# Last layer with matrix and rest side by side in one 512-column matmul, and scores in 64x32 tiles

**Profiler page.** One profiled execution on the slowest core, in us unless ns is written; L12 is line 12 of the kernel. 1 busy time (PEld: TensorE's weight loads), 2 busy tenths in 40 slices (PEclk: granted clock), 3 DMA queues, 4 the chain that ended last, 5 costly groups with the idle time before them and its releaser, 6 DMA issues.

```text
span 1210.1 us, 19020 instructions
## 1 busy us (share of the span) xinstructions
PE 1198.5 (99%) x7068; PEld 1029.6 (85%) x7068; DVE 744.0 (61%) x1026; ACT 558.4 (46%) x902; POOL 220.8 (18%) x327
## 2 busy tenths in 40 slices
PE   8999999999999999999999999999999999999998
PEld 6667777777878788988899988999889998889997
DVE  4666545465867774475588556786456883567632
ACT  6764444342433421245654456554555544554422
POOL 0000000047777898550000000000000000000000
PEclk9999999999999999999999999999999999999999
DMA  9976353547877756757676776867767677776797
GB/s 303 338 221 189 121 176 114 169 149 243 275 263 247 255 188 230 270 180 238 194 255 184 219 228 194 256 185 217 227 195 257 185 217 225 193 209 183 200 305 293
DMA packets 159539, 265.95 MB, mean 220 GB/s; under 512 B 20960, under 2 KB 47584, under 8 KB 157408
## 3 DMA queue, kind: packets, MB, share of 16 engines
q1 hardware_dynamic: 141312, 247.53, 65.2%
q10 hardware_dynamic: 18144, 17.31, 4.1%
HBM read 196.61 MB, written 68.16 MB: 219 GB/s over the span
## 4 chain that ended last, share of the span: by engine, by line
PE 96%; DVE 2%; DMA 1%; issue 1%; ACT 0%; ACTq 0%; SPq 0%; DVEq 0%
PE acc L1495 27%; PE acc L1374 15%; PE ab L1386 15%; PE ab L1477 14%; PE att L1477 11%; PE acc L1359 4%; PE ab L1528 2%; PE acc L1544 2%; PE att L1315 1%; PE att L1285 1%; PE att L1268 1%; PE att L1305 1%; PE ab L1268 1%; PE ab L1396 1%; PE att L1324 1%
## 5 line engine op out<-in xcount | busy, mean ns | idle before, releaser
L1495 PEld LDWEIGHTS acc<-ring,slot 128*128 128x128 f32 x2688 | 323.2, 192 | 0.3
L1495 PE MATMUL acc<-ring,slot 128*128 128x256 f32 x2688 | 323.3, 283 | 0.0
L1374 PE MATMUL acc<-mid,wb 128*128 128x512 f32 (+1 forms) x864 | 198.9, 379 | 0.4 <-DVE mid L1098 0.4
L1151 DVE SCALAR_TENSOR_TENSOR slot<-keep,slot 128x1024 fp32r<-128x1024 f32 x112 | 137.3, 1226 | 99.5 <-ACT slot L878 99.5
L1386 PE MATMUL ab<-at,sw 128*128 128x512 f32 x768 | 193.3, 397 | 1.3 <-ACT stage_a L789 1.3
L1477 PE MATMUL ab<-xc,ring 128*128 128x512 f32 x768 | 190.6, 389 | 0.1
L878 ACT ACTIVATE slot<-keep 128x1024 fp32r<-128x1024 f32 x112 | 118.8, 1061 | 145.2 <-PE acc L1495 145.1
L1374 PEld LDWEIGHTS acc<-mid,wb 128*128 128x128 f32 x864 | 155.3, 188 | 32.1 <-issue 1.8
L1386 PEld LDWEIGHTS ab<-at,sw 128*128 128x128 f32 x768 | 140.7, 188 | 39.5 <-issue 7.4
L1477 PEld LDWEIGHTS ab<-xc,ring 128*128 128x128 f32 x768 | 143.8, 188 | 30.0 <-ACT x2a L891 0.3
L1477 PE MATMUL att<-xc,ring 128*128 128x512 f32 x576 | 146.2, 389 | 0.0
(11 more groups left out here) (127 smaller groups left out, 1264.1 us busy)
## 6 DMA issues: line engine op xcount, KB each, us to landing
ring<-combos SPq DMA_DIRECT2D x512, 256.0 KB, 2.9
combos<-comb_out SPq DMA_DIRECT2D x64, 512.0 KB, 3.2
raw<-sw_scratch SPq DMA_DIRECT2D x232, 64.0 KB, 2.2
sw_scratch<-stage_a ACTq DMA_DIRECT2D x39, 256.0 KB, 4.0
xR<-in_x SPq DMA_DIRECT2D x8, 1024.0 KB, 6.6
x_scratch<-ystage SPq DMA_DIRECT2D x8, 1024.0 KB, 4.8
xT<-in_x_t SPq DMA_DIRECT2D x7, 1024.0 KB, 7.7
sw_scratch<-stage_b ACTq DMA_DIRECT2D x25, 256.0 KB, 4.0
```

What stands on the lines that cost most here:

```text
L1151: dve.scalar_tensor_tensor(here[:, :, 1, :], g[:, 2 * j:2 * j + 2], 1.0 / 6.0, here[:, :, 0, :].bitcast(F32), ALU.mult, ALU.subtract).then ...
L1374: last = pe.matmul(acc[:, o, 0:cols], w, r, start=m == 0 and i == 0, stop=m == MA - 1 and i == 2)
L1495: last = pe.matmul(dst, w, r, start=fresh and k == 0 and o % 2 == 0 and nth == 0, stop=k == MA - 1 and nth == 2, skip_group_check=True)
```

**Old kernel.**

| | us |
|---|---|
| median of 3 runs (1210.96 to 1212.73) | 1211.18 |
| the profiled execution, its span | 1211.91, 1210.1 |
| TensorE busy (matmuls) | 1198.5, 99% |
| VectorE busy | 744.0, 61% |
| ScalarE busy | 558.4, 46% |
| matmuls of the out stage, L1495, 2,688 of 128x256 | 323.3 busy, mean 283 ns |
| matmuls of the in stage, L1477, 1,344 of 128x512 | 190.6 + 146.2 busy, mean 389 ns |
| TensorE in the chain of waits, L1495 in it, L1285 (scores) in it | 96%, 27%, 1% |

**Computes.**

```python
scores = x @ state.T / sqrt(D); a = softmax(scores); xread = a @ state       # (8, 8, 512, 64)
scores2 = state @ x.T / sqrt(D); a2 = softmax(scores2); sread = a2 @ x       # (8, 8, 32, 64)
x = concat([xread, sread], axis=2).transpose(0, 2, 1, 3).reshape(4608, 512)
h = ((x @ w1) * (x @ w2)) @ w3 @ w_out                  # 512 -> 1024 -> 1024 -> 512
h2 = h @ w_in                                           # 512 -> 2048
out = (h2 * clip(h2 + 3, 0, 6) / 6) @ moe2_w_out        # 2048 -> 512
```

**Modification.** In the out stage the page's main part and rest, which lie next to each other, are the moving operand of one 512-column matmul with the weights' main part; the third product (rest of the weights, main part of the page) is a 256-column matmul into the second half of the same bank. A product is four long and four short matmuls, and one result fills four banks: `acc`, or `ab` and `att` together (`upper`). VectorE adds the two halves of each bank; ScalarE copies only five of the seven results first. Some of VectorE's sums move to other rounds.

The scores are made in 64x32 tiles, eight in place of four matmuls of 128x64 a batch; in the second half of the heads the tiles of a pair of heads are exchanged. Later batches get a transpose ahead of them. ScalarE asks for the first states after the first weights have come; there are 16 transposes at the start in place of 12. In the tail's last two steps all of the first 128 rows come before the last 128, and two of SyncE's last stores go to ScalarE's queue.

```diff
+        upper = ctx.enter_context(nc.psum_tensor("upper", [P, KC, UNIT], F32))
+        ab, att = upper[:, 0:2, :], upper[:, 2:4, :]
...
-        T_AT = {**{4 + j: (1, j) for j in range(4)}, **{10 + j: (2, j) for j in range(4)},
-                16: (3, 0), 17: (3, 1), 20: (3, 2), 22: (3, 3)}
+        T_AT = {**{4 + j: (1, j) for j in range(4)}, 8: (2, 0), 9: (2, 1), 11: (2, 2), 12: (2, 3),
+                16: (3, 0), 17: (3, 1), 20: (3, 2), 23: (3, 3)}
...
-        Y_ADD_AT = {18: 3, 23: 4, 26: 5}
+        Y_AT = {4 * i + 6: i for i in range(6)}
+        Y_SUMS = (0, 1, 2, 3, 5, 7, 9, 10)
+        Y_TAKEN = (0, 1, 2, 4, 6)
...
+        def row_of(g, h):
+            return h ^ g
...
+            act.wait_ge(raw_p_full[0], DMA)
             for h2 in range(2):
                 dst = st_raw[h2 * D:(h2 + 1) * D, 0, :].rearrange("p (k c) -> p k c", c=P)
                 act.dma_start(dst, by_half[h2]).then_inc(states_in[0], DMA)
...
-                    for half in range(2):
-                        act.activation(dst[:, 2 * half:2 * half + 2, :],
-                                       acc[:, banks + half, :].rearrange("p (j c) -> p j c", c=2 * P),
-                                       ACT.Copy).then_inc(y_taken, 1)
+                act.activation(y_of(i), (acc if i != 1 else upper)[:, :, 0:2 * P], ACT.Copy)\
+                    .then_inc(y_taken, 1)
...
+            def summed(q, i):
+                banks = acc if PRODUCTS[i][0] == "x" else upper
+                main, rest, dst = banks[:, :, 0:2 * P], banks[:, :, 2 * P:4 * P], y_of(i)
+                if i in Y_TAKEN:
+                    dve.wait_ge(y_taken, 5 * q + Y_TAKEN.index(i) + 1)
+                else:
+                    dve.wait_ge(used, after("out", q, i, MA - 1))
+                if i in (3, 5):
+                    dve.wait_ge(y_sum, 10 * q + Y_SUMS[i])
+                    dve.tensor_tensor(dst, main, dst, ALU.add).then_inc(y_sum, 1)
+                    dve.wait_ge(y_sum, 10 * q + Y_SUMS[i] + 1)
+                    dve.tensor_tensor(dst, rest, dst, ALU.add).then_inc(y_sum, 1)
+                else:
+                    dve.tensor_tensor(dst, rest, dst, ALU.add).then_inc(y_sum, 1)
+                if i == 4:
+                    dve.wait_ge(y_sum, 10 * q + Y_SUMS[4] + 1)
+                    dve.tensor_tensor(dst, p5c[:, :, :], dst, ALU.add).then_inc(y_sum, 1)
...
+                if not isinstance(u, int):
+                    pe.transpose(att[:, 0, 0:P], ident[:, :], ident[:, :])
...
-                    for pair in range(2):
-                        rows = slice(pair * D, (pair + 1) * D)
-                        k = 2 * g + pair
-                        last = pe.matmul(att[rows, g, :], stT[:, k, rows], xs[:, k, :],
-                                         start=True, stop=True)
+                    for h in range(4):
+                        rows = slice(h % 2 * D, (h % 2 + 1) * D)
+                        cols = slice(h * NS, (h + 1) * NS)
+                        own = row_of(g, h)
+                        k = 2 * g + h // 2
+                        last = pe.matmul(att[own * NS:(own + 1) * NS, g, :], stT[rows, k, cols],
+                                         xs[rows, k, :], start=True, stop=True)
...
-            for _ in range(12):
+            for _ in range(16):
                 pe.transpose(att[:, 0, 0:P], ident[:, :], ident[:, :])
...
                 for o in range(KC):
-                    dst = acc[:, banks + o // 2, o % 2 * 2 * P:(o % 2 + 1) * 2 * P]
-                    for nth, (w, r) in enumerate(split3(slot[d % SLOTS][:, k % 2], ring_out[s % RING],
-                                                        slice(o * P, (o + 1) * P))):
-                        last = pe.matmul(dst, w, r, start=fresh and k == 0 and o % 2 == 0 and nth == 0,
-                                         stop=k == MA - 1 and nth == 2, skip_group_check=True)
+                    pe.matmul(banks[:, o, :], here[:, 0, o * P:(o + 1) * P],
+                              page.rearrange("p x c -> p (x c)"),
+                              start=fresh and k == 0, stop=False, skip_group_check=True)
+                for o in range(KC):
+                    last = pe.matmul(banks[:, o, 2 * P:4 * P], here[:, 1, o * P:(o + 1) * P],
+                                     page[:, 0, :], start=False, stop=k == MA - 1,
+                                     skip_group_check=True)
                 last.then_inc(used, 1)
...
             for c in range(2, MB + 2):
                 if c < MB:
                     tail_in(c)
-                tail_out(c - 2)
+                if c < MB:
+                    tail_out(c - 2, (0, 1))
+            for o in range(2):
+                for c in range(MB - 2, MB):
+                    tail_out(c, (o,))
```

More of the change, by code:

```diff
@@ L173, in attention_mlp_kernel @@
         acc = ctx.enter_context(nc.psum_tensor("acc", [P, KC, UNIT], F32))
-        ab = ctx.enter_context(nc.psum_tensor("ab", [P, 2, UNIT], F32))
-        att = ctx.enter_context(nc.psum_tensor("att", [P, 2, UNIT], F32))
+        upper = ctx.enter_context(nc.psum_tensor("upper", [P, KC, UNIT], F32))
+        ab, att = upper[:, 0:2, :], upper[:, 2:4, :]
         combos_dram = nc.dram_tensor("combos", (2 * MA, 8, P, UNIT), F32, kind="Internal").ap()
@@ L227, in attention_mlp_kernel @@
         y_taken = sem("y_taken")
-        y_added = sem("y_added")
+        y_sum = sem("y_sum")
+        y_last = sem("y_last")
         y_done = sem("y_done")
@@ L417, in attention_mlp_kernel, with y_of @@
         X_AT = {7: 0, 10: 1, 13: 2, 14: 3, 20: 4, 24: 5, 25: 6}
-        T_AT = {**{4 + j: (1, j) for j in range(4)}, **{10 + j: (2, j) for j in range(4)},
-                16: (3, 0), 17: (3, 1), 20: (3, 2), 22: (3, 3)}
+        T_AT = {**{4 + j: (1, j) for j in range(4)}, 8: (2, 0), 9: (2, 1), 11: (2, 2), 12: (2, 3),
+                16: (3, 0), 17: (3, 1), 20: (3, 2), 23: (3, 3)}
         X_REST_AT = {8: 0, 10: 1, 14: 2, 15: 3, 21: 4, 25: 5, 27: 6}
         X_ADD_AT = {9: 1, 12: 2, 19: 4, 24: 6}
-        Y_ADD_AT = {18: 3, 23: 4, 26: 5}
+        Y_AT = {4 * i + 6: i for i in range(6)}
+        Y_SUMS = (0, 1, 2, 3, 5, 7, 9, 10)
+        Y_TAKEN = (0, 1, 2, 4, 6)
+        def y_of(i):
+            one, two = slice(0, 2 * P), slice(2 * P, 4 * P)
+            return {0: ystage[:, :, one], 1: p5c[:, :, :], 2: y_u[:, :, one], 3: y_u[:, :, one],
+                    4: y_u[:, :, two], 5: ystage[:, :, one], 6: ystage[:, :, two]}[i]
         X_TAIL_HI = {2: (0,), 3: (1,), 4: (2, 3), 5: (4,), 6: (5,), 7: (6,)}
@@ L589, in store_second @@
             def store_second(q):
-                sp.wait_ge(y_added, 6 * q + 4)
+                sp.wait_ge(y_sum, 10 * q + Y_SUMS[5])
                 sp.dma_start(rows[2 * q + 1, 0:S, :].rearrange("(j p) n -> p j n", p=P), y_u[:, :, :])\
@@ L594, in store_first @@
             def store_first(q):
-                sp.wait_ge(y_added, 6 * q + 6)
-                sp.wait_ge(y_taken, 10 * q + 10)
+                sp.wait_ge(y_sum, 10 * q + Y_SUMS[7])
                 sp.dma_start(rows[2 * q, 0:S, :].rearrange("(j p) n -> p j n", p=P), ystage[:, :, :])\
@@ L645, in _ @@
                         store_first(p)
-            sp.wait_ge(y_added, 6 * PAIRS + 1)
-            for q in range(4):
+            sp.wait_ge(y_last, 1)
+            for q in range(2, 4):
                 sp.dma_start(rows[4 + q, S:ROWS, :], y_u[q * NS:(q + 1) * NS, 1, :])\
@@ L697, in store_piece @@
                 gb, cc, h = piece_of(p)
-                dst = sw_dram[2 * cc:2 * cc + 2, h % 4, BG * gb:BG * (gb + 1), :, h // 4, :]
+                dst = sw_dram[2 * cc:2 * cc + 2, row_of(h // 4, h % 4), BG * gb:BG * (gb + 1), :, h // 4, :]
                 act.dma_start(dst.rearrange("m b n c -> (b n) m c"),
@@ L739, in step @@
                         last = act.activation(dst[rows, 2 * g:2 * g + 2, u, :],
-                                              own[rows, :, h2 * NS:(h2 + 1) * NS], ACT.Copy)
+                                              own[rows, :, row_of(g, h2) * NS:(row_of(g, h2) + 1) * NS], ACT.Copy)
                     last.then_inc(drained[i % 2], 1)
@@ L923, in window @@
                 relu(g21, xbank)
-            def take(q, dst, banks, i):
-                act.wait_ge(used, after("out", q, i, MA - 1))
-                for half in range(2):
-                    act.activation(dst[:, 2 * half:2 * half + 2, :],
-                                   acc[:, banks + half, :].rearrange("p (j c) -> p j c", c=2 * P),
-                                   ACT.Copy).then_inc(y_taken, 1)
-            left_half, right_half = slice(0, 2 * P), slice(2 * P, 4 * P)
             def taken(q, i):
@@ L941, in taken @@
                         act.wait_ge(stored_t, DMA * q)
[L942 to L954, removed]
+                elif i == 1 and q > 0:
+                    act.wait_ge(y_sum, 10 * (q - 1) + Y_SUMS[5])
+                elif i == 2 and q > 0:
+                    act.wait_ge(stored_u, DMA * q)
```

(55 more changed lines are left out.)

**Effect.** New time over old: 0.9933, so faster.

The changed kernel took 1203.93 us (median of 6 runs, 1203.05 to 1205.76) beside 1211.71 us for the kernel before (6 runs, 1210.96 to 1212.73): a ratio of 0.9933, with a 95% interval of 0.992 to 0.9946. It gained 7.8 us where 16 were forecast.

What follows compares the result with a forecast made beforehand. The prediction took TensorE, busy for 99% of the span, to bound the kernel. Its sum was 1211.2 - 11.6 (out stage) - 5 (scores) - 0.5 (tail), plus 1 us for stalls: 1195 us, range 1189 to 1203.

Steps and rivals of the forecast that it cites:

- the later request for the states: At the start, ScalarE's request for the first states: said to change little, with no term in the sum.
- The scores: Eight batches in 64x32 tiles: 1.1 us each, not 1.87, saving 6 us less about 1 us for four added transposes.
- The out stage: Last layer's 224 products: four long and four short matmuls replace twelve short, 0.052 us less each, 11.6 us in all.
- the 1,388 of the prediction: Out stage, ns per product: 4 x 227 for long matmuls plus 4 x 120 for short, against 1,440 before.
- VectorE: Out stage additions: at most some 2.3 us behind in the first three pairs; no stall, or under 1 us a pair.
- The tail: At the end, two of SyncE's four issues (1.76 us together) move to ScalarE, saving 0.5 us.

**Why the prediction was wrong.**

**The main cause: the later request for the states, which the prediction said "changes little" and gave no term in its sum, costs 6 us.** With that one wait taken out of the changed kernel, and nothing else, it took 1197.9 us in place of 1203.9, inside the predicted range of 1189 to 1203. The traces show two places. The first is the start: ScalarE waits for the first weights before it asks for the states, at 3.35 us in place of 0.74. Their conversion, ahead of which it stands 3.81 us for the states themselves, moves from 8.58 to 10.95, and TensorE's first product with them from 10.91 to 13.05. (ScalarE's table load of 1.28 us, which used to run while the first weights were on their way, now stands behind the wait too, and the first conversion of weights moves from 3.41 to 5.99 us; but it is the states that TensorE waits for.) The second place is an idle in the first in stage, next.

How much of the start's 2.2 us is left later differs from trace to trace. In the trace without the wait, some 3.4 us at 1.2 GHz follow (granted clock 0.59 from 12 to 16 us), and TensorE begins the in stage half a microsecond later than in the changed kernel (526.5, not 526.0); the whole 4.4 us between these two traces come from the second place. With the pages of the next paragraph asked for early in both kernels, the wait costs 3.0 us (1201.8 and 1198.8), and TensorE begins the in stage 1.8 us later; by that, about half of the 6 us belongs to the second place.

**A co-runner that the prediction left out: GpSimd's sums and the order of SyncE's queue.** The prediction followed VectorE as the only engine that could hold TensorE up. GpSimd forms sums of the two weight matrices, and SyncE stores them and loads them again as pages of the ring. In the first in stage TensorE needs page 4 after four products, but SyncE asks for it only behind the last store of GpSimd's sums. The trace of the changed kernel, GpSimd and then SyncE's queue:

```profile
508.93 2.58 POOL L700 CAST comb_out<-comb 128x256 fp32r<-128x256 f32 x2 [11.18 <-DMA combos<-comb_out]
...
530.68 1.42 POOL L703 TENSOR_TENSOR comb_out<-comb,comb_out 128x256 fp32r<-128x256 f32 x2
```

```profile
498.83 33.70 SPq L573 DMA_DIRECT2D combos<-comb_out  x6
532.59 4.08 SPq L599 DMA_DIRECT2D ring<-combos  x8
```

SyncE's queue in the kernel before:

```profile
532.91 4.07 SPq L584 DMA_DIRECT2D ring<-combos  x8
```

GpSimd stands for 11 us because its output buffer is still being stored, and ends at 532.1 us, against 532.4 before; the pages are asked for at 532.6, against 532.9. TensorE came 3.4 us sooner (526.0, not 529.4) and met the same pages at nearly the same time: page 4 landed at 536.42 us, against 536.81. It stood idle for 2.26 us, went on at 536.51, and the granted clock fell behind that:

```profile
534.00:537.00 3.00, 0.74 (x4) 0.47 (x3) 0.69 (x1) 0.00 (x0) 0.00 (x0) 1.00 1.01 290
537.00:540.00 3.00, 3.00 (x10) 2.35 (x10) 0.69 (x1) 1.46 (x3) 0.00 (x0) 0.63 1.01 346
540.00:544.00 4.00, 4.00 (x17) 3.22 (x16) 3.05 (x5) 2.01 (x4) 0.00 (x0) 0.85 0.99 353
```

The columns are the stretch, its length, busy time of TensorE, its weight loads, VectorE, ScalarE and GpSimd, and then the granted clock: 0.63 over 3 us and 0.85 over 4 are together 3.4 us at 1.2 GHz ((0.37 x 3 + 0.15 x 4) x 2), which costs 1.7. With the idle that is 4.0 of the 4.2 us by which the first in stage grew. When the four pages were asked for ahead of GpSimd's last two stores, the idle and the low clock were gone from the trace, and the median fell to 1201.8; when the states were asked for at once, GpSimd ended at 525.4 us, and they were gone as well. With both, 1198.8: the two remove the same idle. How the wait bears on GpSimd stays open. Without the wait GpSimd was busy for 5.5 us less (217.5, not 223.0) and started only 0.8 us sooner; with both edits, so without the wait as well, it was busy for 223.5 us and ended as late behind the start of the in stage (6.0 us) as in the changed kernel (6.1).

**The scores: right in size, but swallowed.** Forecast were 1.1 us a batch in place of 1.87, measured 1.02: 0.85 us in each of eight batches, less four transposes of 0.2, is 6.0 us of TensorE. The Trainium skill, page "TensorEngine Tiling (Array Packing)", section Tiling Modes, has eight tiles of 64x32 and says that "Different tiles can execute LdWeights and Matmul in parallel"; the trace agrees, with 16 matmuls of 512 columns within 1.09 us where eight in two tiles took 1.94. The time shows nearly all of these 6 us only where nothing else waits: with the states asked for at once the tiles are worth 5.5 us (1203.4 with the old scores, 1197.9 with the tiles), and with the wait 3.8.

**The out stage: right in mechanism, mis-sized by a third.** The term was 52 ns in each of 224 products, 11.6 us; measured are 36 ns (1,440 to 1,404), 8.1 us, so 3.5 us are missing here. The prediction took 227 ns for a matmul of 512 columns (a long one) from a stage where all are long. Four long ones between short ones take 232 ns each. With eight long and eight short ones at a time a product took 1,397 ns: the excess over the 1,388 of the prediction about halves with the number of changes of length.

**VectorE: right.** The prediction expected that ten additions of 1,024 elements a pair in place of six of 512 let it fall behind without stalling TensorE, and kept 1 us. In an out stage of the changed kernel VectorE works almost without a pause from 776.28 to 799.54 us, that is, behind ScalarE; TensorE's waits hold no line of the out stage, and the 1 us was not needed.

**The tail: right in sum, in part by luck.** Forecast were 0.5 us from moving two of the last stores to another queue, measured 1.1. From the start of TensorE's last 18 matmuls to the end it is 8.38 us in place of 8.55, so the end gave 0.2. The rest fell in the middle of the tail, where TensorE of the kernel before is held up by a page of the ring (idle for 0.32 us at 1176 us), which the prediction did not speak of.

The sum as measured: 8.1 (out stage) + 6.0 (scores) + 1.1 (tail) - 2.6 (start, 6.0 less the 3.4 us by which the in stage began sooner) - 4.2 (first in stage) = 8.4, where the spans of the profiled executions differ by 8.6.

**What to carry to other kernels.**

A kernel whose TensorE is 99% busy can still have a second chain that runs just beside it: before time taken off TensorE is counted as gained, look for the next queue that hands it data and ask when that queue was served, and by whom. A wait set ahead of an engine's first request holds back that request and all that the engine does behind it, once-only work such as a table load too. And a pace is read from matmuls in the order in which they will stand, not from a stage of one length.

**What the runs showed of the hardware.**

- A 512-column matmul right behind 256-column ones takes about 234 ns from start to start, behind others of its own length 227; the first product of an out stage, which follows a stage of long ones, is the quicker one (1,379 ns, the later ones 1,400 to 1,406). VectorE's load doesn't show in it: the last pair, with less for VectorE to do (58.4 us busy in 75.6, 69.0 in 78.6 before), has the same pace. With eight long and eight short ones at a time, each long one still to another bank, a product takes 1,397 ns.
- An idle of 2.26 us in the midst of a busy stretch was followed by 3.4 us at 1.2 GHz; the waits of 2.0 to 3.2 us at the start were followed by one in some traces (0.59 from 12 to 16 us with the states at once, 0.52 from 13 to 20 us with the old scores) and not in others (1.00 from 10 to 20 us in the changed kernel).
- The granted clock of the kernel before is not full throughout, though its rows say 1.00: the profile's first record of it there is of 10.3 us, and from 5.95 to 9.96 us the 512-column matmuls start 427 ns apart, as they do where the granted clock is 0.50, 1.2 GHz (from 12 to 14 us in the trace with the states at once), and not 227. So the 10.91 us at which its first product with the states starts is no best case: in two kernels that also ask for the states at once, it starts at 9.91 and 10.35.
- GpSimd's addition of 128x256 takes 0.74 us or 1.60 in the same unit of work of the changed kernel:

```profile
513.06 0.74 POOL L688 TENSOR_TENSOR comb<-comb_in 128x256 f32<-128x256 f32 x1
...
514.76 1.60 POOL L691 TENSOR_TENSOR comb<-comb,comb_in 128x256 f32<-128x256 f32 x1
```

  VectorE, at the same time:

```profile
512.32 0.74 DVE L1100 CAST mid<-left 128x256 fp32r<-128x256 f32 x1
...
514.00 1.75 DVE L1117 TENSOR_TENSOR xc<-x2a,xc 128x1024 fp32r<-128x1024 f32 x1
```

  The slow addition stands beside an operation of VectorE with two inputs in SBUF, which takes 1.75 us here and 1.22 in an out stage, where GpSimd is idle; the next addition and the next operation (516.44 and 515.68 us) take 1.60 and 1.75 again. The Trainium skill, page "SBUF — State Buffer", section Who interferes with whom, says that such an operation contends with a GpSimd instruction that reads SBUF; the trace agrees. Whether it accounts for the 5.5 us by which GpSimd's busy time differs between two kernels was not tried.
